# Token numbers of slot 0: from a table in memory to a comparison on VectorE and one matmul

**Profiler page.** One profiled execution on the slowest core, in us unless ns is written; L12 is line 12 of the kernel. 1 busy time (PEld: TensorE's weight loads), 2 busy tenths in 40 slices (PEclk: granted clock), 3 DMA queues, 4 the chain that ended last, 5 costly groups with the idle time before them and its releaser, 6 DMA issues. The chain is left out here.

```text
span 1308.9 us, 17489 instructions
## 1 busy us (share of the span) xinstructions
PE 1211.9 (93%) x5746; PEld 776.0 (59%) x5747; DVE 843.3 (64%) x1690; ACT 620.6 (47%) x1032; POOL 556.2 (42%) x622
## 2 busy tenths in 40 slices
PE   2658999999999999999999998994999999999996
PEld 1436758758668578587686585772444444444443
DVE  7999998898999999989989997062111111111110
ACT  3455775776776857757757767240011111111110
POOL 2444664664654846646636557036111111111120
PEclk9977999999999999999999999997899999999998
DMA  9000011000011000010100000030441534340000
GB/s 354 13 9 17 10 49 40 26 9 17 19 38 49 19 25 18 9 37 21 57 17 10 17 1 1 17 135 19 157 154 36 182 135 156 136 163 32 23 6 0
DMA packets 31625, 73.02 MB, mean 56 GB/s; under 512 B 5658, under 2 KB 5658, under 8 KB 31040
## 3 DMA queue, kind: packets, MB, share of 16 engines
q1 hardware_dynamic: 25984, 62.43, 13.5%
q0 software_dynamic: 5568, 9.65, 2.3%
HBM read 64.55 MB, written 11.45 MB: 58 GB/s over the span
## 5 line engine op out<-in xcount | busy, mean ns | idle before, releaser
L667 DVE MAX8 tops<-scores_left 128x8 f32<-128x576 f32 x432 | 304.3, 745 | 0.0
L367 POOL TENSOR_TENSOR probs<-scores,probs 128x576 f32<-128x576 f32 x144 | 217.0, 1530 | 65.4 <-ACT probs L478 64.9
L921 PE MATMUL dense_banks<-weights,h_T 128*128 128x512 f32 x512 | 234.8, 602 | 10.4 <-POOL h_T L387 10.4
L910 PE MATMUL dense_banks<-x_T,weights 128*128 128x256 f32 x1024 | 234.9, 382 | 0.0
L669 DVE MATCH_REPLACE8 scores_left<-tops,scores_left 128x576 f32<-128x576 f32 x288 | 211.4, 740 | 0.0
L910 PEld LDWEIGHTS dense_banks<-x_T,weights 128*128 128x128 f32 x1024 | 190.1, 190 | 34.8 <-issue 11.1
L1038 PE MATMUL score_banks<-weights,x_gathered_T 128*128 x400 | 183.0, 601 | 1.0 <-DVE x_gathered_T L815 1.0
L1057 PE MATMUL dense_banks<-weights,expert_h_T 128*128 x400 | 183.8, 592 | 0.0
L921 PEld LDWEIGHTS dense_banks<-weights,h_T 128*128 128x128 f32 x512 | 93.0, 191 | 114.4 <-issue 95.1
L820 DVE COPY expert_h_T<-dense_banks 128x512 f32<-128x512 f32 x25 | 17.3, 692 | 186.3 <-PE dense_banks L1048 186.3
L667 DVE MAX8 tops<-scores 128x8 f32<-128x576 f32 x144 | 101.4, 745 | 46.0 <-ACT scores L492 45.9
(11 more groups left out here) (149 smaller groups left out, 1439.2 us busy)
## 6 DMA issues: line engine op xcount, KB each, us to landing
weights<-in_moe_w SPq DMA_DIRECT2D x16, 2048.0 KB, 10.9
k_T<-in_k_T SPq DMA_DIRECT2D x16, 320.0 KB, 3.2
v_rows<-in_v_blocks SPq DMA_DIRECT2D x16, 320.0 KB, 3.4
y_rows<-y_rows_sb SPq DMA_DIRECT2D x18, 256.0 KB, 2.0
q_T<-in_q_tiles SPq DMA_DIRECT2D x16, 256.0 KB, 3.0
weights<-in_moe_w_in SPq DMA_DIRECT2D x1, 4096.0 KB, 17.2
weights<-in_moe_w_out SPq DMA_DIRECT2D x1, 4096.0 KB, 24.6
q_T_blocks<-in_q_mixed SPq DMA_DIRECT2D x2, 512.0 KB, 3.9
```

What stands on the lines that cost most here:

```text
L367: nc.gpsimd.tensor_tensor(ex, SS[:, u % 3, i, :], ex, ALU.subtract).then_inc(s["masked_done"], 1)
L667: V.max(top, src).then_inc(s["tops_done"], 1)
L910: last = MM(HO[:, f % 2, 0:BT], win[:, kd, f * P:(f + 1) * P], XT[:, m % 2, kd, :], start=kd == 0, stop=kd == KD - 1)
L921: last = MM(HO[:, t, :], HS[:, f, t * P:(t + 1) * P], wout[:, f, :], start=f == 0, stop=f == NF - 1)
```

**Timings so far.**

| what | value |
|---|---|
| time, median of 3 runs | 1310.02 us (1308.95 to 1310.45) |
| time of the profiled execution, and its span | 1311.28 us, 1308.9 us |
| busy: PE, DVE, ACT, POOL | 1211.9, 843.3, 620.6, 556.2 us |
| PE busy from 901.5 to 916.8 us | 0.00 us |
| PE busy from 932 to 962 us | 30.00 us |
| one slot of the expert stage (score_banks L1029 at 934.28, 949.34, 964.39) | 15.05 us |
| waits of PE for `x_gathered` in the whole span | 1, of 15.4 us |

**Task.**

```python
# x: 2304 tokens x 512, from the dense layer
logits = x @ w_gate                      # 8 experts
e_idx = np.argmax(logits, axis=1)
gate_w = softmax(logits)[np.arange(N), e_idx]
eom = 1.0 / (1.0 + np.exp(-(x @ w_output_gate)))
for e in range(E):
    mask = e_idx == e
    h = np.maximum(x[mask] @ w1[e], 0.0)
    out[mask] = gate_w[mask, None] * eom[mask, e, None] * (h @ w2[e])
```

**Patch.** VectorE compares each token's table row with the numbers 0 to 127 (slot 0 is the first 128 rows of expert 0), multiplies the hits by (token number - NOBODY), and sums over the tiles: the 16 early tiles in one set of three operations of 128x2048 elements, the late two in one of 128x256. The two partial sums are added, one matmul against a column of ones sums over the partitions, and VectorE adds NOBODY back. Rows that no token has come out as NOBODY, as in the table. GpSimd gathers slot 0 by these numbers, ahead of its wait for the table. Slot 0's table rows are still read, for its gate factors and its output; that read now stands after slot 1's.

```diff
# GpSimd, after the last table write
+            pool.wait_ge(s["ids_cleared"], 1)
+            for i in range(2):
+                pool.wait_ge(y_stored[i], 16 * (NT // 2))
+            pool.wait_ge(s["first_ids_ready"], 1)
+            pool.indirect_dma_start(
+                out=XG[:, 0, :], out_offset=None, in_=y_dram,
+                in_offset=bass.IndirectOffsetOnAxis(ap=first_ids[:, 0:1], axis=0),
+                bounds_check=N - 1, oob_is_err=False).then_inc(gathered[0], 16)
             pool.wait_ge(s["addr_ready"], 1)
             pool.wait_ge(s["table_written"], 16 * (NT + 1))
-            for i in range(2):
-                pool.wait_ge(y_stored[i], 16 * (NT // 2))
...
-            pool.wait_ge(s["ids_cleared"], 1)
+            load_ids(1, 1)
             load_ids(0, 0)
-            load_ids(1, 1)
             load_ids(2, 2)
-            gather(0, 0, 0)
             gather(1, 1, 0)
# VectorE
+            def pick_first(ts, out):
+                by_place = [P, ts.stop - ts.start, P]
+                hot = FOH[:, ts, :]
+                link(V.tensor_tensor(hot, col[:, 7, ts].unsqueeze(2).to_broadcast(by_place),
+                                     place_r[:].unsqueeze(1).to_broadcast(by_place), ALU.is_equal))
+                link(V.tensor_tensor(hot, hot, token[:, ts].unsqueeze(2).to_broadcast(by_place), ALU.mult))
+                link(V.tensor_reduce(out, hot.rearrange("p t r -> p r t"), AX.X, ALU.add))
...
             V.memset(XG[:], 0.0).then_inc(s["ids_cleared"], 1)
+            pick_first(early, FTOK[:, 0, :])
...
             place(late)
+            pick_first(late, FTOK[:, 1, :])
+            V.tensor_tensor(FTOK[:, 2, :], FTOK[:, 0, :], FTOK[:, 1, :], ALU.add).then_inc(s["first_picked"], 1)
...
             link(V.tensor_scalar(tiles[:], tiles[:], 1.0, None, ALU.max))
+            dve.wait_ge(s["first_summed"], 1)
+            V.tensor_scalar(first_ids[:], SPB[:, 0, 256:257], float(NOBODY), None, ALU.add).then_inc(s["first_ids_ready"], 1)
# TensorE, after the last count of the ranks
+            pe.wait_ge(s["first_picked"], 1)
+            MM(SPB[:, 0, 256:257], FTOK[:, 2, :], ones[:, 0:1], start=True, stop=True).then_inc(s["first_summed"], 1)
```

More of the change, by code:

```diff
@@ L186, in build @@
         slot_off = sb("slot_offset", [P, SLOTS + 2])
+        token = sb("token_numbers", [P, NT])
+        place_r = sb("slot_places", [P, P])
+        first_ids = sb("first_ids", [P, 1], I32)
         att = ctx.enter_context(ExitStack())
@@ L215, in build @@
         YO = sb("expert_y", [P, 2, DM], stack=rt)
+        FOH = sb("first_place_onehot", [P, NT, P], stack=rt)
+        FTOK = sb("first_tokens", [P, 3, P], stack=rt)
         SP = ctx.enter_context(nc.psum_tensor("score_banks", [P, 4 * 512], F32))
@@ L229, in build @@
                  "table_written rows_ready ids_cleared experts_loaded xgT_filled xgT_copied "
-                 "eh_done relu_done ehT_done ehT_copied slot_done y_scaled tri_done oh_ready "
+                 "eh_done relu_done ehT_done ehT_copied slot_done y_scaled first_picked first_summed first_ids_ready tri_done oh_ready "
                  "pe_waits pool_waits").split()
@@ L351, in _ @@
             const(pool.iota(pair[:, :, 0], [[P, NT]], base=0, channel_multiplier=1))
+            const(pool.iota(token[:], [[P, NT]], base=-NOBODY, channel_multiplier=1, **exact))
+            const(pool.iota(place_r[:], [[1, P]], base=0, channel_multiplier=0, **exact))
             const(pool.memset(table_init[:, :, 1], 0))
```

**Outcome.** About level: a run takes 0.14% less time than it did.

| what | before | changed |
|---|---|---|
| time, median of 22 runs each | 1310.47 us (1308.75 to 1312.83) | 1308.78 us (1306.9 to 1310.35) |
| ratio, 95% interval | 1 | 0.9986 (0.9980 to 0.9993) |
| time of the profiled execution, and its span | 1311.28 us, 1308.9 us | 1309.69 us, 1308.0 us |
| wait of PE for slot 0's tokens | 15.4 us | 8.3 us |

The changed kernel is faster by 0.14%, about 1.7 us, where 7.0 us were forecast. The second wait is the shorter one also because TensorE now has a small matmul inside the gap.

A forecast was written before the change was run, and what follows sets the result against it. It took TensorE's 15.4 us wait for slot 0's tokens as the bound: without the table write's landing and read back, TensorE starts 7.05 us earlier, so 1310.0 - 7.0 = 1303.0 us, range 1300.8 to 1305.8.

The forecast's parts named there:

- Where the change acts, and that a shift of slot 0's start reaches the end: TensorE stands still 15.4 us before slot 0, never waits for tokens afterwards, so an earlier start reaches the end one for one.
- The early pick fits into 16 us of idle VectorE time, so it costs nothing: On VectorE, three operations of about 2.2 us fit into the 16 us it waited for the last logits.
- The late pick costs 1.65 us, and the matmul hides: After late placement at 903.0: three operations of about 0.45 us, an add of 0.3; matmul hidden behind four VectorE operations.
- The gather starts at 906.25, just after the table writes: Slot 0's numbers stand at about 905.95, after GpSimd's last table write ends at 905.63; the gather starts at 906.25.
- The gather takes 3.40 us: Slot 0's gather takes 3.40 us as before, landing at 909.65; TensorE starts at 909.8, 7.05 us earlier.
- queueing behind table writes in flight: Slot 0's gather may queue behind table writes still in flight, up to a microsecond or so.
- The sum: Whole kernel: 1310.0 - 7.0 = 1303.0 us.
- The slot list is only just no later than the gather: Slot list ready at 909.5, against the gather landing at 909.65, so a still faster gather would gain nothing.
- The half clock moves with the work: Same slow start at half clock, moved with the work; a shift of its end is worth a microsecond or two.
- The way to slower, slot 1's gather colliding with the expert's load: Slot 1's gather beside the second expert's load lands after about 936; TensorE waits 9 us, time 1312 us; slower 0.02.

**Why the prediction was wrong.**

The change lets GpSimd gather slot 0's tokens by numbers that VectorE and one matmul work out, ahead of the wait for the table; 7.0 us were forecast, and 1.7 us measured (ratio 0.9986, interval 0.9980 to 0.9993).

**The main cause: the early pick holds up GpSimd.** VectorE's comparison and multiplication of 128x2048 elements run just when GpSimd issues the first indirect table writes. The first took 5.16 us instead of 1.11 and the second 1.89 instead of 0.97, so the 16 early writes ended 4.9 us later. 2.25 us of GpSimd's idle time absorbed part of that; the last writes, and the gather behind them, came late. With the early pick left out (slot 0 gathers 128 fixed tokens) the kernel took 1304.8 us, ratio 0.9965, 4.0 us less than the changed one. TensorE began slot 0 3.2 us earlier, counted from the early placement (VectorE's cast of the 16 tiles' table rows, which lets GpSimd write): the gather started 1.9 us earlier and took 4.24 us instead of 5.53. The other 0.7 us are a shorter stretch at half clock. With the pick's two operations done twice it took 1310.9 us. With two one-input reduces of 2048 elements in place of the pick (and the same fixed tokens) it took 1305.9 us, and no table write was longer than 1.11 us: only operations of a certain kind shut GpSimd out.

The Trainium skill, SBUF — State Buffer, "Who interferes with whom", states that VectorE and GpSimd share a pair of SBUF ports, that an operation with two SBUF inputs contends with a GpSimd instruction that reads SBUF, that doubled two-port modes contend too, and that a reduce does not. The runs agree for the two-input operations and the reduces: 5.16 us under the former, 0.97 under the latter; no run here shows which mode an operation ran in. The Trainium skill infers there from a probe that a two-input operation leaves descriptor writing alone; here indirect DMAs, whose row numbers lie in SBUF, were held up (5.16 us instead of 1.11), and the measurement decides.

Point by point:

- *Where the change acts, and that a shift of slot 0's start reaches the end*: right. In the changed kernel TensorE waits for tokens once, as before, and slot 1 began 2.31 us earlier where slot 0 began 2.28 us earlier. Only with the gather moved ahead of the late writes did it wait for slot 1's too, 0.63 us.
- *The early pick fits into 16 us of idle VectorE time, so it costs nothing*: this is the step that failed. It did fit, VectorE had 7.99 us of idle time left, and the two operations were sized well (2.2 us forecast, 2.23 and 2.29 measured; the reduce took 3.68). But its cost fell on another engine, which was on the path. Idle time of the engine that does the work was taken for the whole price.
- *The late pick costs 1.65 us, and the matmul hides*: right, both. It took 1.65 us, and four operations of VectorE lay between the last sum and the numbers.
- *The gather starts at 906.25, just after the table writes*: counted from the early placement, 25.81 us; measured 28.47. Without the early pick the gather starts at 26.53, so 1.9 of these 2.66 us go with the early pick. The other 0.7 us are mostly GpSimd's reaction: from the end of the numbers' operation to the gather's start 0.9 us pass when nothing hides it, where 0.3 was assumed. In the changed kernel's own profile the 1.9 us have two parts. Its clock fell sooner, so the late placement came 0.8 us later than in the run without the pick, and the numbers were ready at 26.39; with 0.9 us of reaction the gather could have started at 27.3, and the held-up writes cost 1.2 us beyond that. In the run in which the gather waits for the table writes the late placement came sooner, 22.62 us after the early one instead of 23.50, and the last table write still began at 27.25 us (27.20 in the changed kernel): GpSimd's writes, not the late placement, set the gather's start.
- *The gather takes 3.40 us*: 5.53 measured, the second mis-sized term. The prediction allowed up to a microsecond or so for queueing behind table writes in flight; it was 2.1. With the gather made to wait for the writes it started 3.6 us later and took 3.51 us, and TensorE began only 1.5 us later (1310.0 us). With the gather issued ahead of the late writes it took 3.5 us. So part of the wait that the change removed was no longer a wait by semaphore, but still one in the queue.
- *The sum*: 7.05 us forecast at the start of slot 0, less 1.9 (early pick), 0.7 (mostly GpSimd's reaction) and 2.1 (queueing), gives 2.3; the two traces show 36.42 - 34.14 = 2.28 us. The medians differ by 1.7 (0.9 to 2.6 by the interval). Some 0.4 us of the gain were lost at the very end: from the start of the last output write to the end of the span 9.19 us pass in the profile before, 9.57 in that of the changed kernel and 9.5 to 9.6 in all the other runs. The prediction had no such term, and no run shows its cause.
- *The slot list is only just no later than the gather*: it was ready at 911.31 and the gather landed at 915.47, so it never mattered.
- *The half clock moves with the work*: right. It was at 0.50 when slot 0 began in both traces, and the first twelve matmuls took 8.40 and 8.38 us. In the other runs they took 7.19 to 8.39, so this stretch alone shifts a single execution by up to 1.2 us; the prediction had allowed a microsecond or two.
- *The way to slower, slot 1's gather colliding with the expert's load*: did not happen in the changed kernel; slot 1's gather was not waited for.

What stays open: what makes an operation of the kind that shuts GpSimd out (the small one that did so has one full-size input and a column of factors), what a held write waits for, and what holds the gather's first packets in the DMA engines.

**What to carry to other kernels.**

Work moved into an engine's idle time is free only if it shares nothing with an engine that is on the path: before putting a long two-input VectorE operation beside GpSimd's indirect DMAs, look at what GpSimd is doing just then, and prefer operations that did no harm there, here reduces and a memset. One input is no safe sign, as a small tensor_scalar also held a table write. A DMA issued right behind small scattered writes on the same queue can be slower for it (here 5.53 us against 3.51), so removing the semaphore wait gains only what the queue does not take back. Count a gain from a common event ahead of the change (here the early placement), as the stages before it vary by 1 to 2 us from run to run.

**What the runs showed of the hardware.**

- A VectorE operation that is only queued can shut GpSimd out. With a 0.17 us operation (tensor_scalar of 128x128 float32, SBUF to SBUF) queued behind a 1.76 us memset, a table write beside the memset took 3.09 us; with the two in the other order it took 1.11.
- Writes get through at the seams between VectorE operations, one each: with four two-input operations of 2.2 to 2.3 us in a row, table writes came every 2.2 to 2.3 us instead of every 1.27 once the first was through, and each ended 0.84 us after a seam.
- A gather issued 1.27 us after the start of a scattered table write on the same queue took 5.53 us (5.70 at 1.28 us, in the run with the operations done twice); 2.09 us after, 4.24 to 4.32 in three runs; after all had landed, 3.51. The gather's first 16 packets lasted 1.4 to 2.8 us each in the changed kernel and at most 0.7 in the last case. The Trainium skill, DMA: Bandwidth & Descriptors, "Queues, rings and completion order", says that a DMA's semaphore increment lands only after every earlier write from the same DMA engine; this alone does not account for the 5.53 us: the gather's data itself moved late (16 GB/s between 912 and 913 us, 139 between 914 and 915), and with the 3.88 us that the last table write took to land in the run with the wait it would have landed at about 912.5 (an estimate), 2.9 us before the gather.
- The clock fell to half while TensorE still had the last small matmuls to do, at 901 us before (granted clock 0.65 from 901.0 to 901.5) and at about 900 us in the changed kernel's profile (0.84 from 899.5 to 900.0, 0.50 after). There five pairs of counting matmuls took 2.3 us instead of 1.4, and the late placement came 23.5 us after the early one instead of 22.5. GpSimd's late writes hid it in that run.
